# The prologue of a fused mLSTM and two-expert-layer kernel: another order of its steps on TensorE, ScalarE and DVE, and more filler matmuls

## What was changed

Only the prologue is touched, and within it:

- `filler` is written by GpSimd, as its first instruction, not by DVE.
- The fillers stand elsewhere and are more, 18 instead of 14: six at the start as before, one behind the first turned column, one behind each spread group of chunk 0 but the first, one between the two halves of the scores, four in and ahead of the sums, and three more between the steps behind them.
- Chunk 0's spread groups come in the order 1, 0, 2, 3 (`ORDER`).
- Chunk 1's first column is turned right behind the first scores, into a free part of bank 7, and DVE waits for it ahead of `gate_columns(0)`.
- On DVE `split_top(1)` and the copy of that column stand ahead of both `mix`; the two `x_low` follow each other.
- On TensorE chunk 1's spread of quarter 1 stands between the two `turn_y`; that of quarter 0 follows the second, ahead of `turn_gates(1)`, and is taken out of the first tile pair.
- On ScalarE the output gate is opened and unit 0 split ahead of `gate_exponentials(1)`; `weights_from_rows(1, 1)` stands ahead of the splits of units 1 and 2.

```diff
@@ GpSimd
+        pool.memset(filler[:, :], 1.0).then_inc(filler_ready, 1)
         pool.memset(ident[:, :], 0.0).then_inc(pool_link, 1)
@@ ScalarE
         weights_from_rows(0, 3)
-        gate_exponentials(1, 1)
         output_gate(0, NB)
         split_high(act_, 0)
+        gate_exponentials(1, 1)
         act_.wait_ge(c_dve, 1)
         for b in range(NB):
             x_high(y_turned, acc, b, b + 1, y_high)
+        weights_from_rows(1, 1)
         split_high(act_, 1)
         split_high(act_, 2)
-        weights_from_rows(1, 1)
@@ DVE
         weigh_scores(0, 1)
+        dve.wait_ge(a_turned, 2)
         gate_columns(0, True)
         weigh_scores(0, 2, acc)
         weigh_scores(0, 3, acc)
+        split_top(1)
+        dve.tensor_copy(cols[:, 0:NH], inter[:, 2 * P:2 * P + NH]).then_inc(a_cols, 1)
         for b in range(NB):
             mix(0, b, True)
-        x_low(acc, 0, y_high, 1, x_ready)
-        split_top(1)
-        dve.wait_ge(a_turned, 2)
-        dve.tensor_copy(cols[:, 0:NH], hidden[0][:, 0:NH]).then_inc(a_cols, 1)
-        x_low(acc, 1, y_high, 2, x_ready)
+        for b in range(NB):
+            x_low(acc, b, y_high, b + 1, x_ready)
@@ TensorE
             elif c == 1:
                 pe.wait_ge(cols_ready, 1)
+                pe.wait_ge(a_cols, 2)
...
-                for q in (0, 2, 3):
+                for q in (2, 3):
                     mask_rows(1, q)
                     spread_rows(1, q)
...
-        for q in range(NQ):
+        for q in ORDER:
             spread_rows(0, q)
+            if q != 1:
+                keep_dense(1)
...
-        keep_dense(DENSE[1])
+        turn_first_column(1, inter[:, 2 * P:2 * P + NH])
+        keep_dense(1)
         scores_of(0, 1, 0, True, acc)
         scores_of(0, 1, 1, True, acc)
-        keep_dense(DENSE[2])
-        turn_first_column(1, hidden[0])
         for b in range(NB):
-            sum_chunk(0, b, 0, True)
-            sum_chunk(0, b, 1, True)
+            for part in range(2):
+                keep_dense(1)
+                sum_chunk(0, b, part, True)
+        keep_dense(1)
         for b in range(NB):
             sum_state(0, b)
-        turn_gates(1, True)
+        keep_dense(1)
         turn_y(0, 0, True)
-        keep_dense(DENSE[3], hidden[1])
-        turn_y(0, 1, True)
         pe.wait_ge(top_split, 2)
         mask_rows(1, 1)
         spread_rows(1, 1)
+        keep_dense(1)
+        turn_y(0, 1, True)
+        pe.wait_ge(sums_read, 2)
+        mask_rows(1, 0)
+        spread_rows(1, 0)
+        turn_gates(1, True)
         steps(0, 1, 2, True)
```

More of the change, by code:

```diff
@@ L36, in build @@
     RING = 4
-    DENSE = (6, 2, 3, 3)
+    ORDER = (1, 0, 2, 3)
     LAG = 2
@@ L484, in weights_from_rows @@
         def weights_from_rows(c, q):
[L486 to L489, removed]
+            act_.wait_ge(spread0, NQ * c + ORDER.index(q) + 1)
+            if c > 0:
                 act_.wait_ge(sums, q // 2 + 1)
@@ L745, in exponents_of @@
             if turned is not None:
-                dve.wait_ge(spread0, q + 1)
+                dve.wait_ge(spread0, ORDER.index(q) + 1)
             elif q % 2 == 0:
@@ L844, in _ @@
         dve.sem_inc(last_low, 1)
-        dve.memset(filler[:, :], 1.0).then_inc(filler_ready, 1)
         dve.memset(m_new[:, :], NEG).then_inc(dve_link, 1)
@@ L1209, in turn_first_column @@
             pe.wait_ge(scanned, c + 1)
-            pe.transpose(to[:, 0:NH], rows[c][0:NH, :], ident[0:NH, 0:NH]).then_inc(a_turned, 1)
+            pe.transpose(to, rows[c][0:NH, :], ident[0:NH, 0:NH]).then_inc(a_turned, 1)
         pe.sem_inc(outs, RING)
         pe.wait_ge(filler_ready, 1)
-        keep_dense(DENSE[0])
+        keep_dense(6)
         pe.wait_ge(c_pool, 4)
@@ L1217, in _ @@
             mask_rows(0, q)
-        turn_first_column(0, inter)
+        turn_first_column(0, inter[:, 0:NH])
+        keep_dense(1)
         pe.wait_ge(top_split, 1)
         pe.wait_ge(c_pool, 6)
-        for q in range(NQ):
+        for q in ORDER:
             spread_rows(0, q)
+            if q != 1:
+                keep_dense(1)
         pe.wait_ge(a_cols, 1)
```

## What the kernel has to compute

```python
for t in range(S):
    m_new = np.maximum(f_gate[:, :, t] + m, i_gate[:, :, t])
    f_stab = np.exp(f_gate[:, :, t] + m - m_new)
    i_stab = np.exp(i_gate[:, :, t] - m_new)
    C = f_stab * C + i_stab * outer(v_t, k_t)
    n = f_stab * n + i_stab * k_t
    y[:, :, t] = sigmoid(o_gate_t) * (C q_t) / max(abs(n q_t), 1)
x = y as (B * S, H * D)
h = x @ w_in;  x = (h - tanh(h)) @ w_out                 # first layer
h = x @ w_in2; out = (h * tanh(softplus(h))) @ w_out2    # second layer
```

## Baseline

| | us |
|---|---|
| median of 3 runs | 445.5 |
| the three runs | 443.59, 446.42, 445.5 |
| the profiled execution | 445.47 |
| its span in the trace | 443.6 |
| TensorE busy | 433.2 (98%) |
| DVE busy | 272.7 (61%) |
| ScalarE busy | 277.9 (63%) |
| GpSimd busy | 162.4 (37%) |
| mean granted clock of TensorE | 0.985 |

### Its profile

How to read it: one execution, slowest core, us unless ns; L and a number is a source line. 1 busy time by engine, 2 the same in 40 slices (tenths; PEclk the granted TensorE clock), 3 DMA queues, 4 the chain that set the end, 5 groups by cost and what they waited for, 6 DMA issues and landing times.

```text
span 443.6 us, 9490 instructions
## 1 busy us (share of the span) xinstructions
PE 433.2 (98%) x3497; PEld 421.5 (95%) x3497; DVE 272.7 (61%) x552; ACT 277.9 (63%) x478; POOL 162.4 (37%) x129
## 2 busy tenths in 40 slices
PE   8899899999999999999999998999999999999997
PEld 4789899999999999999999998999999999999996
DVE  7784975758558675934636765767645664575460
ACT  6668436425622752462257479898797779777991
POOL 4446622321422122142209405454422451254243
PEclk9889799999999999999999999999999999999999
DMA  7991230141016013700043030000000000000001
GB/s 212 301 295 66 58 142 0 50 131 71 0 48 197 0 48 102 236 2 0 1 144 94 26 120 0 1 2 32 0 31 0 0 30 0 0 30 2 1 0 61
DMA packets 14862, 28.11 MB, mean 63 GB/s; under 512 B 1585, under 2 KB 7473, under 8 KB 14833
## 3 DMA queue, kind: packets, MB, share of 16 engines
q1 hardware_dynamic: 14444, 26.72, 19.2%
q10 hardware_dynamic: 388, 0.99, 0.8%
HBM read 25.71 MB, written 2.00 MB: 62 GB/s over the span
## 4 chain that ended last, share of the span: by engine, by line
PE 79%; ACT 8%; DVE 8%; issue 3%; POOL 1%; POOLq 1%; DMA 0%; SPq 0%; ACTq 0%; DVEq 0%
PE bank L1093 35%; PE bank L1101 31%; PE bank L1061 5%; PE bank L1034 2%; PE bank L1046 2%; DVE act_lo L217 2%; PE bank L1077 1%; DVE act L826 1%; PE bank L1071 1%; ACT soft L616 1%; ACT soft L619 1%; ACT act_hi L627 1%; ACT L619 1%; ACT act L515 1%; ACT act_hi L521 1%
## 5 line engine op out<-in xcount | busy, mean ns | idle before, releaser
L1093 PE MATMUL bank<-x_lo,wi_hi 128*128 128x256 f32 x576 | 155.8, 285 | 0.0
L1101 PE MATMUL bank<-wo_hi,act_hi 128*128 128x320 f32 x384 | 120.0, 313 | 2.9 <-POOL act_lo L455 1.6
L1101 PE MATMUL bank<-wo_lo,act_hi 128*128 128x320 f32 x384 | 118.6, 309 | 0.0
L1101 PE MATMUL bank<-wo_hi,act_lo 128*128 128x320 f32 x384 | 118.6, 309 | 0.0
L1093 PE MATMUL bank<-x_hi,wi_hi 128*128 128x256 f32 x384 | 111.6, 291 | 0.0
L1093 PEld LDWEIGHTS bank<-x_lo,wi_hi 128*128 128x128 f32 x576 | 111.4, 193 | 0.0
L1093 PE MATMUL bank<-x_hi,wi_lo 128*128 128x256 f32 x384 | 109.4, 285 | 0.0
L455 POOL TENSOR_TENSOR act_lo<-hid,act_hi 128x512 fp32r<-128x512 f32 x48 | 66.5, 1416 | 97.2 <-ACT act_hi L627 97.2
L217 POOL TENSOR_TENSOR act_lo<-act,act_hi 128x512 fp32r<-128x512 f32 x28 | 36.0, 1286 | 121.2 <-ACT act_hi L521 121.2
L1101 PEld LDWEIGHTS bank<-wo_hi,act_hi 128*128 128x128 f32 x384 | 72.2, 188 | 4.5 <-issue 3.0
L1093 PEld LDWEIGHTS bank<-x_hi,wi_hi 128*128 128x128 f32 x384 | 74.1, 193 | 0.9
(11 more groups left out here) (110 smaller groups left out, 607.1 us busy)
## 6 DMA issues: line engine op xcount, KB each, us to landing
stage<-w_out SPq DMA_DIRECT2D x8, 640.0 KB, 5.9
decay<-neg_top_rows SPq DMA_DIRECT2D x8, 512.0 KB, 3.8
stage<-w_in SPq DMA_DIRECT2D x6, 512.0 KB, 6.5
ks<-k_t SPq DMA_DIRECT2D x12, 160.0 KB
kt<-k_tok SPq DMA_DIRECT2D x6, 320.0 KB, 5.7
out<-out_sb SPq DMA_DIRECT2D x12, 160.0 KB, 1.8
v<-v_tok SPq DMA_DIRECT2D x5, 328.0 KB, 5.1
qs<-q_t SPq DMA_DIRECT2D x10, 160.0 KB
```

The lines of the kernel that those rows point to most:

```text
L1093: last = pe.matmul(dst, w, x, start=(n == 0), stop=(n == len(parts) - 1))
L1101: last = pe.matmul(dst[b][:, 0:DM], a[:, t], w[:, j, :], start=(first and n == 0), stop=(last_tile and n == 2))
```

## On the chip

New time over old: 0.9961, so close to no change.

The changed kernel took 443.26 us in the median of 20 runs (442.78 at the lowest), the kernel before 445.68 in as many (443.59 at the lowest). The ratio, taken as said in the next paragraph, is 0.9961 with a 95% interval of 0.9949 to 0.9972, so 0.4% or 1.7 us faster: more than noise, and within 1%.

A forecast was written before the change was run, and what follows sets the result against it. The prologue chain through DVE to the first residue, with DVE's two-operand instructions waiting for GpSimd's, was taken as the bound. From 445.47 us, +0.4 (turns) and -1.2 (clock) gave 444.7 us, range 441.5 to 448.0.

The forecast's parts named there:

- TensorE's start: Prologue: x is complete and the first expert matmul starts at 20.5 us instead of 21.42.
- The new wait before tile pair 2: TensorE, through with tile pairs 0 and 1 at about 27.1 us, idles to 30.6 for the residue: 3.5 us.
- The turns of DVE and GpSimd: Chunk 2's scan on DVE alternates with GpSimd's instructions; first residue at 29.9 us, not 29.49: +0.4 us.
- B: Rival, DVE's scan held less long: residue at 26.9 to 28 us, total 443.3 or 442.3; chance 0.28.
- A: Main case, DVE's scan held by GpSimd: first residue about where it was, total 444.7 us; chance 0.48.
- The lower bound of this term, -2.6: DVE's scan running freely behind `wo_lo`: first residue at 26.9 us against 29.49, a gain of 2.6 us.
- The clock's term of -1.2: TensorE's half-clock stretch at 48.92 to 55.74 us becomes less likely: -1.2 us, bounds -3.4 to +0.5.
- what it costs: Price of TensorE's half-clock stretch from 48.92 us, by its own work: at least 1.25, at most 3.4 us.
- C: Rival: B, and TensorE's half-clock stretch at 48.92 us goes wholly; -2.2 - 2.6, total 440.7 us; chance 0.08.
- The sum: Whole kernel: +0.4 - 1.2 against the profiled execution of 445.47 us gives 444.7 us.
- D: Rival, slower: TensorE's new 3.5 us idle drops its clock for two stretches, 6.8 us; total 448.1 us; chance 0.10.
- E: Rival: fillers fail to hold the clock, 14.78 to 18.20 us stays at half; total 447.2 us; chance 0.06.

The follow-up runs named there:

- after_late_start: The changed kernel with eight more fillers directly ahead of the first expert matmul; median 443.35 us, ratio 0.9956 to the kernel before.
- scan_first: The changed kernel with DVE's scan of chunk 2's gates and first residue ahead of weight unit 1's low part; median 440.11 us, ratio 0.9890.
- after_gpsimd_waits: The changed kernel with GpSimd waiting for DVE's scan of chunk 2's gates before unit 2's low part; median 440.20 us, ratio 0.9872.
- before_fill_48: The kernel before with five fillers in TensorE's wait ahead of chunk 1's second sums at 48.35 us; ratio 0.9996.
- scan_first_few_fillers: scan_first without the seven fillers from the sums of chunk 0 on; ratio 0.9897 to the kernel before, runs from 439.69 to 442.39 us.
- no_late_fillers: The changed kernel without the seven fillers from the sums of chunk 0 on; median 442.57 us, ratio 0.9948 to the kernel before.

## Afterwards

### Why the prediction was right or wrong

The time forecast was 444.7, the measured median 443.3, inside the range of 441.5 to 448.0, of the forecast sign and kind (within 1%). By its own steps:

- **TensorE's start.** Forecast 20.5 us, found 19.61, with the 2 us wait gone and the clock full through 14.8 to 25. Two terms were too long: the state sums take 0.75 us at full clock and I had left them at the 1.25 of the half-clock row, and the sums of chunk 0 ended at 15.34, not 15.75. The new wait before tile pair 2, forecast 3.5 us, is 2.66. That TensorE's own 3 us would not be seen in the total is right, and after_late_start shows it.
- **The turns of DVE and GpSimd.** Right in kind, shown by scan_first and after_gpsimd_waits; `cum` and the rows ran to 26.0 and 28.0 by forecast and to 24.9 and 26.7 in the trace. The term was priced at +0.4 and measured -1.15. Of the 1.55 between them, 0.9 is that `wo_lo` started earlier (at 21.36, by forecast at 22.25), handed on from TensorE's start; 0.1 is `wo_lo` itself, 0.35 that GpSimd's first half was already running when the scan met it, and 0.2 what follows the rows. `kw` took its turn one instruction later than forecast: its keys were late for `top`, which I had named under B, and it blocked `m_new` instead, for about as long. What happened is A's mechanism. That the measured median is B's 443.3 to the tenth is luck: the residue lies between B's 26.9 to 28 and A's 29.9, and the first out tile at 32.01 between B's 31.5 and A's 33. The lower bound of this term, -2.6, was also added up wrongly: 2.6 behind 23.9 is 26.5 and not 26.9, before a blocking is taken off, and with the scan free the residue came 4.0 us earlier in scan_first than in the changed kernel.
- **The clock's term of -1.2.** Wrong, though the clock did what was forecast: it fell in 30.4 to 33.8, where it cost nothing (the residue of tile pair 3 comes 16.93 us behind the first one in both kernels), and stayed full at 49 to 56. The step that failed is "what it costs": I priced a half-clock stretch by TensorE's own work (1.25 to 3.4 us) and never asked what came second. The full clock did bring the residue of tile pair 5 1.1 us closer, and DVE's next collision with GpSimd gave it back but for 0.12 us. C's sign, full clock from 45 to 56, so came true without C's 2.6 us.
- **The sum.** +0.4 - 1.2 = -0.8 was forecast; -1.15 - 0.12 = -1.27 is found between the two profiled executions, of 1.34 measured. The terms were off by 1.55 and 1.1 us in opposite directions. That they nearly cancel is luck, and the total looks better than its parts.
- **What the profiled pair does not hold.** The ratio says 1.7 us, the pair 1.34. The executions of before spread from 443.6 to 447.4 us, and in those listed at 445.5 and more the clock granted over the whole run is mostly 0.985 (0.992 for a few, 0.973 for the slowest); those of the changed kernel all have 0.992 or more. In the profile of before_fill_48, an execution of the same prologue as before's, half clock lasts from 14.6 to 27.6 and the residue comes at 30.94 instead of 29.49. That the fillers remove such executions fits this and scan_first_few_fillers, and was not shown; how many tenths of the 1.7 us it explains was not measured.

D did not come true: the clock fell once behind the new idle, for about 3.4 us, and under ScalarE's exponentials. E did not either.

### What to carry to other kernels

Before pricing a wait that goes, follow the chain past it to the next instruction that joins it: here 2 us of TensorE's wait were bought with a new one of 2.7 us, and full clock for 7 us was worth 0.1, because a collision behind it gave back the rest. Where DVE has small instructions with two SBUF operands on that chain, look at what GpSimd runs beside them: 16x128 elements cost 1.8 us there, and one wait on GpSimd, which makes it later, made the changed kernel 3 to 4 us faster. Moving the short chain first, and the long weight work behind it, did the same.

### What the runs showed of the hardware

A DVE instruction on 16x1 elements, `m_new`, took 1.74 us in scan_first and 1.07 in the changed kernel, when GpSimd held a two-operand instruction, and 0.15 otherwise: the price of the collision is what is left of GpSimd's instruction, not the size of the one that waits. The two engines took turns: in the changed kernel `cum` got in between the two halves of `wi_lo`, the rows between the second half and `kw`. Also unexpected: no_late_fillers and the changed kernel, at 1.2 and at 2.4 GHz from 14.6 to 18.0, brought TensorE to the same point within 0.05 us.
